# Local attention: the last slots of two heads side by side, and another order of the local results

**Profile.** How to read it: one execution, slowest core, us unless ns; L and a number is a source line. 1 busy time by engine, 2 the same in 40 slices (tenths; PEclk the granted TensorE clock), 3 DMA queues, 4 the chain that set the end, 5 groups by cost and what they waited for, 6 DMA issues and landing times.

```text
span 683.4 us, 12796 instructions
## 1 busy us (share of the span) xinstructions
PE 673.7 (99%) x4767; PEld 598.9 (88%) x4767; DVE 438.3 (64%) x836; ACT 405.2 (59%) x857; POOL 204.9 (30%) x301
## 2 busy tenths in 40 slices
PE   7899999999999999999999999999999999999998
PEld 4678889889889899999899988999889998899986
DVE  6788887665662233358787879966665676555563
ACT  4668976555564756466566666654544766444544
POOL 5898854554523555402122231400000000000000
PEclk9999999999999999999999999999999999999999
DMA  8973422222000000536434445443222336322202
GB/s 278 276 226 129 140 91 78 77 76 77 26 1 1 1 1 1 185 139 226 176 138 166 179 155 211 129 179 109 108 108 107 119 128 242 142 110 107 108 2 92
DMA packets 20286, 82.78 MB, mean 121 GB/s; under 512 B 1920, under 2 KB 8064, under 8 KB 17152
## 3 DMA queue, kind: packets, MB, share of 16 engines
q1 hardware_dynamic: 20224, 81.96, 34.6%
HBM read 62.56 MB, written 19.40 MB: 120 GB/s over the span
## 4 chain that ended last, share of the span: by engine, by line
PE 96%; DVE 3%; issue 1%; ACT 1%; POOL 0%; ACTq 0%; POOLq 0%; DVEq 0%
PE ps L1683 29%; PE ps L1660 26%; PE ps L1546 15%; PE ps L1508 15%; PE ps L1528 2%; PE ps L1480 2%; PE ps L1430 1%; PE ps L1415 1%; PE ps L1466 1%; PE ps L1440 1%; PE ps L1455 1%; PE ps L1555 1%; DVE soft L1124 0%; PE ps L1444 0%; DVE xT L1175 0%
## 5 line engine op out<-in xcount | busy, mean ns | idle before, releaser
L1660 PE MATMUL ps<-y_parts,w_parts 128*128 128x384 f32 x1008 | 184.7, 336 | 0.0
L1660 PEld LDWEIGHTS ps<-y_parts,w_parts 128*128 128x128 f32 x1008 | 177.2, 188 | 3.8 <-ACT part L973 0.2
L1683 PE MATMUL ps<-wo,g_hi 128*128 128x512 f32 x576 | 178.2, 390 | 0.0
L1683 PEld LDWEIGHTS ps<-wo,g_hi 128*128 128x128 f32 x576 | 107.5, 188 | 20.6
L1683 PE MATMUL ps<-wo,g_lo 128*128 128x512 f32 x288 | 113.0, 392 | 0.0
L1318 DVE TENSOR_TENSOR h<-ps,part 128x384 f32<-128x384 f32 x72 | 40.0, 555 | 99.7 <-PE ps L1660 99.5
L1546 PE MATMUL ps<-ln_hi,w_split 128*128 128x384 f32 x384 | 103.3, 339 | 0.0
L973 ACT ACTIVATE part<-ps 128x384 f32<-128x384 f32 x72 | 35.2, 489 | 70.8 <-PE ps L1660 70.8
L1508 PE MATMUL ps<-w_split,x_hi 128*128 128x512 f32 x288 | 72.8, 395 | 0.7 <-DVE xT L1179 0.5
L1546 PEld LDWEIGHTS ps<-ln_hi,w_split 128*128 128x128 f32 x384 | 69.8, 188 | 0.0
L1546 PE MATMUL ps<-ln_lo,w_split 128*128 128x384 f32 x192 | 64.3, 335 | 0.0
(11 more groups left out here) (116 smaller groups left out, 956.8 us busy)
## 6 DMA issues: line engine op xcount, KB each, us to landing
w_parts<-w_kept SPq DMA_DIRECT2D x16, 1792.0 KB, 7.3
w_kept<-w_parts SPq DMA_DIRECT2D x8, 1792.0 KB, 6.7
qk_in<-in_qk SPq DMA_DIRECT2D x16, 586.0 KB, 3.9
vblk<-in_v_blocks SPq DMA_DIRECT2D x16, 384.0 KB, 5.7
v<-in_v_rows SPq DMA_DIRECT2D x16, 288.0 KB
result<-o_sb SPq DMA_DIRECT2D x18, 256.0 KB, 6.0
xT<-in_w_in SPq DMA_DIRECT2D x8, 512.0 KB, 7.8
raw_wo<-in_w_out SPq DMA_DIRECT2D x8, 512.0 KB, 8.6
```

Source lines behind the costliest of these rows:

```text
L1660: last = nc.tensor.matmul(product_ps(s, k), w[:, m, a, c, :], y_parts[:, n, b, c, :], start=(not adds and c == 0 and m == 0 and n == 0), s ...
L1683: last = nc.tensor.matmul(o_ps(tile), g[n][:, t * P:(t + 1) * P], wo[:, p, w, f, :], start=(first and m == 0), stop=(done and m == 2))
```

**Timings so far.**

- median of 3 runs: 683.69 us (682.97 to 684.0)
- span of the profiled execution: 683.4 us
- TensorE busy (share of the span): 673.7 us (99%)
- VectorE busy: 438.3 us (64%)
- ScalarE busy: 405.2 us (59%)
- GpSimd busy: 204.9 us (30%)
- TensorE busy, 10 to 40 us: 25.81 us of 30
- TensorE busy, 50 to 215 us: 164.9 us of 165

**Computes.**

```python
q, k, v: (4, 8, 576, 64) float32
out_d = sm_attn(mean of 4 rows of q, of k, of v)     # 144 x 144 scores
out_up = np.repeat(out_d, 4, axis=2)
mask = np.abs(pos[:, None] - pos[None, :]) < 4
scores = np.where(mask, scale * np.matmul(q, k.transpose(0, 1, 3, 2)), -1e9)
attn = np.exp(scores - max); attn = attn / (sum + 1e-09)
attn_out = out_up + np.matmul(attn, v)
x = attn_out as (2304, 512)
x: h = x @ w_in (512 x 1024); solu = h * softmax(h); layer norm; @ w_out (1024 x 512)
x: g = h * cos(h), h = x @ w_in2 (512 x 2048); @ w_out2 (2048 x 512)
```

**Patch.**

- The slots of the second head are rotated by one: its slot 4 comes first and lies next to slot 4 of the first head. The band mask gets one copy for each head.
- The two last slots are transposed together, 128 x 128 in one operation in place of two of 128 x 64; the copy to SBUF is 128 x 128 in place of 64 x 256.
- The last slot of the second head now lies in the other row half (its v block too), and its result goes to the second bank. The last addition on VectorE becomes two, one for each head, of 64 partitions each.
- The results are computed in the order of blocks 0, 2, 1, 3, 4, 6, 5, 7, 8, 9.

```diff
@@ -121,6 +121,11 @@
     return 4 if k == 2 and s % 2 else k
 
 
+def slot_place(h, s):
+
+    return (s + h) % SLOTS
+
+
 def before_in_banks(i):
 
     return i - 2 if i <= FRONT else i - 1
@@ -150,7 +155,7 @@
         ident = place("ident", [P, P])
         ident_bf = place("ident_bf", [P, P], BF16)
         band = place("band", [P, KEYS])
-        band_bf = place("band_bf", [P, SLOTS, KEYS], BF16)
+        band_bf = place("band_bf", [P, 2, SLOTS, KEYS], BF16)
         quarter = place("quarter", [P, 1])
         minus_half = place("minus_half", [P, 1])
         gs = place("gs", [P, FC1])
@@ -209,7 +214,7 @@
         kgT = [place(f"kgT{n}", [P, G]) for n in range(2)]
         pr = [place(f"pr{n}", [P, 2, SLOTS, KEYS]) for n in range(2)]
         gpr = [place(f"gpr{n}", [P, G // GQ, G]) for n in range(2)]
-        prT = place("prT", [P, 6, P])
+        prT = place("prT", [P, 5, P])
         gprT = place("gprT", [P, 2, G // GQ, 2 * GQ])
         goT = place("goT", [P, G])
 
@@ -744,7 +749,7 @@
                 if x == 0:
                     dst, src = prT[:, 0:4, :], bank.rearrange("p (m q) -> p m q", q=P)
                 elif x == 2:
-                    dst, src = prT[0:KEYS, 4:6, :], bank[0:KEYS, 0:2 * P].rearrange("p (m q) -> p m q", q=P)
+                    dst, src = prT[:, 4, :], bank[:, 0:P]
                 else:
                     dst = gprT[0:GC, x // 2, :, :]
                     src = bank[0:GC, 0:2 * G].rearrange("p (c q) -> p c q", q=2 * GQ)
@@ -1110,7 +1115,7 @@
                 dve.wait_ge(scores_ready, i + 1)
                 dve.wait_ge(prT_ready, 4 * (i - 1))
                 scores = s_ps(i).rearrange("p b (s k) -> p b s k", k=KEYS)
-                nc.vector.tensor_tensor(pr[n][:], scores, band_bf[:].unsqueeze(1).broadcast_to([P, 2, SLOTS, KEYS]),
+                nc.vector.tensor_tensor(pr[n][:], scores, band_bf[:],
                                         ALU.add).then_inc(banded, 1)
 
             def local_shift(i):
@@ -1175,10 +1180,13 @@
                     nc.vector.tensor_tensor(dst[:, :, b], fine,
                                             coarse[:, :, b].unsqueeze(3).broadcast_to([P, 2, gn, FACTOR]),
                                             ALU.add).then_inc(out_added, 1)
-                fine = o_ps_pair(i, 0, 2 * PIECE, LAST).rearrange("p (g r) -> p g r", r=FACTOR)
-                nc.vector.tensor_tensor(pair_columns(i, 4 * PIECE, LAST).rearrange("p (g r) -> p g r", r=FACTOR), fine,
-                                        goT[:, 4 * gn:G].unsqueeze(2).broadcast_to([P, LAST // FACTOR, FACTOR]),
-                                        ALU.add).then_inc(out_added, 1)
+                for h in range(2):
+                    half = slice(h * D, (h + 1) * D)
+                    fine = o_ps_pair(i, h, 2 * PIECE, LAST)[half, :].rearrange("p (g r) -> p g r", r=FACTOR)
+                    dst = pair_columns(i, 4 * PIECE, LAST)[half, :].rearrange("p (g r) -> p g r", r=FACTOR)
+                    coarse = goT[half, 4 * gn:G].unsqueeze(2).broadcast_to([D, LAST // FACTOR, FACTOR])
+                    last = nc.vector.tensor_tensor(dst, fine, coarse, ALU.add)
+                last.then_inc(out_added, 1)
 
             def split_in1(c):
                 dve.wait_ge(raw1_split[0], c + 1)
@@ -1225,11 +1233,13 @@
             dve.wait_ge(ident_steps, 2)
             nc.vector.tensor_copy(ident_bf[:], ident[:]).then_inc(ident_steps, 1)
             dve.wait_ge(band_steps, 5)
-            nc.vector.tensor_copy(band_bf[:], band[:].unsqueeze(1).broadcast_to([P, SLOTS, KEYS])).then_inc(band_steps, 1)
+            nc.vector.tensor_copy(band_bf[:].rearrange("p h s k -> p (h s) k"),
+                                  band[:].unsqueeze(1).broadcast_to([P, 2 * SLOTS, KEYS])).then_inc(band_steps, 1)
             dve.wait_ge(band_steps, 6)
-            nc.vector.memset(band_bf[0:KEYS, 0, 0:PAD], MASKED).then_inc(band_steps, 1)
             past = S + PAD - (NBLK - 1) * BLK
-            nc.vector.memset(band_bf[KEYS:P, SLOTS - 1, past:KEYS], MASKED).then_inc(band_steps, 1)
+            for head in range(2):
+                nc.vector.memset(band_bf[0:KEYS, head, slot_place(head, 0), 0:PAD], MASKED).then_inc(band_steps, 1)
+                nc.vector.memset(band_bf[KEYS:P, head, slot_place(head, SLOTS - 1), past:KEYS], MASKED).then_inc(band_steps, 1)
 
             sum_k(0)
             local_shift(0)
@@ -1405,14 +1415,15 @@
                 else:
                     need(pe, out_added, 3 * (was + 1))
                 for h in range(2 if i < BANDED else 0):
-                    nc.tensor.matmul(s_ps(i)[:, h, :], ident_bf[:], band_bf[:].rearrange("p s k -> p (s k)"),
+                    nc.tensor.matmul(s_ps(i)[:, h, :], ident_bf[:], band_bf[:, h].rearrange("p s k -> p (s k)"),
                                      start=True, stop=False)
                 pe.wait_ge(qk_loaded[n], DMA * (i // 2 + 1))
                 for j in range(NBLK):
                     a, s = j % 2, j // 2
                     for h in range(2):
                         half = slice(h * D, (h + 1) * D)
-                        last = nc.tensor.matmul(s_ps(i)[a * KEYS:(a + 1) * KEYS, h, s * KEYS:(s + 1) * KEYS],
+                        at = slot_place(h, s) * KEYS
+                        last = nc.tensor.matmul(s_ps(i)[a * KEYS:(a + 1) * KEYS, h, at:at + KEYS],
                                                 qk_in[n][half, 0, j * BLK:j * BLK + KEYS],
                                                 qk_in[n][half, 1, j * BLK:j * BLK + KEYS],
                                                 start=(i >= BANDED), stop=(s == SLOTS - 1 or i >= BANDED))
@@ -1436,13 +1447,12 @@
                     pe.wait_ge(probs_ready, i + 1)
                     need(pe, prT_copied, 4 * (before_in_banks(i) + 1))
                     for m in range(4):
-                        s = 2 * (m % 2)
+                        s = 2 * (m % 2) + m // 2
                         last = nc.tensor.transpose(t_ps(i, x)[:, m * P:(m + 1) * P],
                                                    pr[n][:, m // 2, s:s + 2, :].rearrange("p s k -> p (s k)"), ident[:])
                 elif x == 2:
-                    for h in range(2):
-                        last = nc.tensor.transpose(t_ps(i, x)[0:KEYS, h * P:(h + 1) * P],
-                                                   pr[n][:, h, SLOTS - 1, :], ident[:])
+                    both = pr[n][:].rearrange("p h s k -> p (h s k)")[:, (SLOTS - 1) * KEYS:(SLOTS + 1) * KEYS]
+                    last = nc.tensor.transpose(t_ps(i, x)[:, 0:P], both, ident[:])
                 else:
                     c = x // 2
                     if x == 1:
@@ -1470,14 +1480,14 @@
                 last.then_inc(gout_ready, 1)
                 pe.wait_ge(prT_copied, 4 * i + 4)
                 pe.wait_ge(vblk_loaded[n], DMA * (i // 2 + 1))
-                for j in range(NBLK):
+                for j in (0, 2, 1, 3, 4, 6, 5, 7, 8, 9):
                     a, s = j % 2, j // 2
                     count = min(BLK, S - j * BLK)
                     for h in range(2):
-                        m = 2 * h + s // 2 if s < SLOTS - 1 else 4 + h
-                        keys = slice(s % 2 * KEYS, (s % 2 + 1) * KEYS)
+                        m, part = (2 * h + s // 2, s % 2) if s < SLOTS - 1 else (SLOTS - 1, h)
+                        keys = slice(part * KEYS, (part + 1) * KEYS)
                         at = s // 2 * PIECE + a * BLK
-                        last = nc.tensor.matmul(o_ps_pair(i, s % 2, at, count)[h * D:(h + 1) * D, :],
+                        last = nc.tensor.matmul(o_ps_pair(i, part, at, count)[h * D:(h + 1) * D, :],
                                                 vblk[n][keys, h, a, s // 2, :],
                                                 prT[keys, m, a * KEYS:a * KEYS + count], start=True, stop=True)
                 last.then_inc(out_ready, 1)
@@ -1557,7 +1567,7 @@
             pe.wait_ge(warm_set, 1)
             keep_busy(0, 9)
             pe.wait_ge(ident_steps, 3)
-            pe.wait_ge(band_steps, 8)
+            pe.wait_ge(band_steps, 10)
             for i in range(2):
                 scores(i)
                 group_scores(i)
@@ -1714,7 +1724,9 @@
     blocks = np.zeros((PAIRS, 2, KEYS, 2, 2, 3, D), v.dtype)
     for j in range(NBLK):
         a, s = j % 2, j // 2
-        blocks[:, s % 2, :, :, a, s // 2, :] = padded[:, :, j * BLK:j * BLK + KEYS, :].transpose(0, 2, 1, 3)
+        for h in range(2):
+            part = s % 2 if s < SLOTS - 1 else h
+            blocks[:, part, :, h, a, s // 2, :] = padded[:, h, j * BLK:j * BLK + KEYS, :]
 
     halves = w_in2.reshape(2, 2, P, 2, JOINS, P).transpose(4, 2, 0, 3, 1, 5)
     return {
```

**Effect.** Change in run time: +0.21%.

| | before | after |
|---|---|---|
| median of 20 runs, taken together | 683.65 us | 685.14 us |
| span of the profiled execution | 683.4 us | 683.7 us |
| TensorE busy | 673.7 us | 670.4 us |
| VectorE busy | 438.3 us | 445.8 us |
| first hidden layer's first weight load | 39.20 us | 38.14 us |

The changed kernel is slower: ratio 1.0021, 95% interval 1.0015 to 1.0028, so about 1.4 us. Every ratio compares a kernel with runs of the kernel before made in the same series. The median of the kernel before lay between 683.45 and 684.43 us in the different series, so medians of different series should not be compared by themselves.

The account below looks back on a forecast made before the run. TensorE was taken to bound the part where the change acts. From 683.7 us, 1.9 us saved (12 pairs x 0.16) and 1.1 us added gave 682.9 us, with 680.9 to 685.0 us holding 8 times in 10.

Parts of the forecast that it names:

- The joint transpose saves 0.11 us a stage: TensorE, middle of attention: one transpose less saves about 0.11 us for a pair, counted over the full stages' 12 pairs.
- The new order of the local results saves 0.05 us a pair: TensorE's local results, 0.84 us a pair: reaching the scores' rate would save 0.1 us; 0.05 us counted.
- The additional addition costs 0.2 us, of which 0.1 us stays a stage: VectorE's last addition, split: some 0.2 us more in a row, about 0.1 us staying as wait, 1.1 us over 11 stages.
- Where it acts: VectorE's last addition releases the next pair's group scores and has no slack, so a later end moves them.
- The way to the other side that I named: Results gain nothing from order, each added operation stays whole on the path: 16 x (0.2 - 0.11) = 1.4 us, 685.1 us.

**Why the prediction was wrong.**

The forecast was 682.9 us, a gain of about 0.8 us; measured were 685.14 us against 683.65 us, 1.0021 (1.0015 to 1.0028) and outside the range that ended at 685.0 us. The main cause of the loss is the last VectorE addition, which had to become two of 64 partitions when the second head's last results moved to another bank: with only that split in the old kernel it took 686.96 us, ratio 1.0057 (1.004 to 1.0075), and 2.8 us more behind the first hidden layer, where I had put 1.1 us for it. The rest of the change gives part of that back.

- The joint transpose saves 0.11 us a stage: right. One transpose takes 0.11 us where two took 0.22 us, and with the joint transpose alone (the kernel took 683.21 us, ratio 0.9995) stages 4 to 10 were 0.07 to 0.13 us shorter. Its stages 0 to 3 were 0.10 to 0.17 us longer, through an additional ScalarE copy that only this version has.
- The new order of the local results saves 0.05 us a pair: wrong, it saves nothing. With the order alone 683.78 us, ratio 1.0004 (0.9995 to 1.0013). I had compared the results' 0.84 us with 0.74 us of the scores, which holds the tail of the matmuls' records: from first weight load to the next group's it is 0.63 us in both orders. Runs of four matmuls in one row half already overlapped with the other half as well as runs of two; grouped in runs of eight and twelve it took 0.92 us and 686.92 us in all. The rule of the Trainium skill, page "TensorE: Matmul & The Clock Gate", section "Part 3: Packing small matmuls — row/col tiling", that a weight load overlaps matmuls in flight only where the row group differs, agrees with the grouped run. It doesn't say how long a run may be; here runs of four lost nothing against runs of two.
- The additional addition costs 0.2 us, of which 0.1 us stays a stage: this is the step that failed. It was priced as if two halves overlapped like two whole operations. Measured from the start of the addition to the start of the next operation it is 0.58 us for the two halves and 0.18 us for the whole, 0.40 us more. The half on partitions 64 to 127 begins only when the operation before it has ended, and the operation behind it only when it has ended; the others overlap by about 0.08 us. Two pieces by columns, of all 128 partitions, take 0.24 us and left the kernel at 683.74 us, ratio 0.9994 (0.9985 to 1.0003).
- Where it acts: I saw the group scores' wait, which had no slack; right, results to group scores went from 1.95 to 2.24 us, and in the old kernel an earlier release shortened it to 1.82 us. I treated stages 0 to 3 like the others and missed that the additions stand there in front of VectorE's product of the hidden layer, which releases the next hidden layer. They lie on the chain there, 0.40 us more less the 0.11 us saved, and gave 1.17 us, the larger part of the loss; stages 4 to 10 gave 0.65 us. The chain of waits of the kernel before had the whole path for stage 0: results, additions, product, hidden layer. In its stages 1 and 2 TensorE's own work was the limit, and VectorE's chain just fitted in.
- What is given back: the last stage with a pair, which has no group scores, became 0.29 us shorter (0.17 us with the split addition alone, 0.12 us with the joint transpose alone). What follows, which the change does not touch, became 0.23 us shorter; it is so with the joint transpose alone too, and why stays open. The sum is 1.17 + 0.65 - 0.29 - 0.23 = 1.30 us, against about 1.4 us by the ratio.
- The way to the other side that I named (each addition whole on the path, order worth nothing, 685.1 us) met the time by luck in part: that the order is worth nothing was right, but its terms were 0.2 us less 0.11 us in 16 pairs, where it really was up to 0.40 us less 0.11 us in fewer of them.

The second head's last results had to go to another bank because of a rule that the Trainium skill states, page "TensorEngine Tiling (Array Packing)", section "Gotcha 1: PSUM Pressure": different row tiles may not access one PSUM bank at once. No run here broke that rule, so none shows it. Putting both heads' last results in one bank behind an ordering wait brought the single addition back, but made the results 0.5 us longer a pair (688.92 us, ratio 1.0061, 1.0048 to 1.0074): the loads behind the wait could not begin before 0.49 us, or the row halves had to be grouped to hide that, and the last four loads, all in one row half and one column half, came 0.058 us apart.

No version beat the kernel before beyond its uncertainty. The nearest are the changed kernel with its banks released one by one and the second bank's additions behind the hidden layer's product (683.5 us, 0.9991, 0.9982 to 1.0001), and the same on the joint transpose alone (683.3 us, 0.9992, 0.9982 to 1.0002). By the trace the latter is 1.3 us shorter behind the first hidden layer, and only about half of that shows in its ratio. The runs at a granted clock of 1.000 show more of it, 682.76 us (six runs) against 683.72 us (26 of the kernel before); three of its eleven runs were at a granted clock of 0.995 to 0.997 and took 684.03 to 684.84 us. More runs would have to show whether the gain holds. Also open is why in stages 4 to 10 an earlier or later group score changes only some of the stages in full.

**What to carry to other kernels.**

Before an operation is split so that another engine saves one, look at what the split one releases, in every kind of stage, and follow each chain to the next large matmul: here 0.11 us saved on TensorE cost up to 0.40 us on VectorE on the same chain. Price small operations from start to start of their neighbours, not by their busy time, and split by columns rather than by partitions where there is a choice. Row halves that alternated every four matmuls were fine enough here, every eight were not; before reordering for it, compare first weight load to first weight load, since the matmuls' tails overlap the next group. If small matmuls must wait for others of the same engine, look at when the wait can end, and give it work that doesn't depend on it; and don't leave several in a row for one row half and one column half.

**What the runs showed of the hardware that was not expected.**

- A VectorE addition on partitions 64 to 127 overlaps with neither neighbour: gaps of 0.01 to 0.03 us on both sides, where additions that begin at partition 0, of 64 or 128 partitions, begin about 0.08 us before their predecessor ends if that began at partition 0 too. The gaps moved with the upper half when the two were swapped. The Trainium skill, page "VectorE: DVE Perf Modes", section "The DRAIN you can't avoid", has the next operation wait until the pipe is empty, unless it is one that is not held, and refers for these to its section "Two Vector instructions with no wait between them". By that section an operation is held, until all earlier ones of VectorE have finished, if an input or the output of it starts in another group of 32 partitions than that of the last operation that read or wrote the same memory. The traces agree in each order tried: the upper half is held, so is what follows it and starts at partition 0 again, and neither the other additions nor a product behind a lower half are. By that rule it is the change of start that costs, so two upper halves in a row should overlap; no run here shows that.
- ScalarE does the like: in the version with two small copies, the second, which reads partitions 64 to 127 and writes 0 to 63, begins 0.01 us after the first one's end in all 16 pairs, where that first one begins 0.10 to 0.12 us before its predecessor's end.
- 64 partitions are no cheaper than 128: 0.26 to 0.28 us against 0.26 to 0.27 us for 112 columns.
- Forty 64 x 64 matmul instructions with 58 columns take 0.63 us in runs of two or of four in one row half, and 0.92 us in runs of eight and twelve.
- A weight load of TensorE that waits for the first two matmuls of its group begins 0.49 us after the group's first load, with two or with four other matmuls between; with eight between, which in one row half take that long, no stall shows.
- Loads of 64 x 64 that follow each other in one row half and one column half start 0.058 us apart; with the two column halves in turn, two start in that time.
